# One activation table, a shorter slot-number path, 16-bit token numbers and filler matmuls in the routing of a fused attention and mixture-of-experts kernel

## What was changed

- ScalarE loads one table that holds both the exponential and the logarithm, right behind the sigmoid of the first stage.
- On VectorE three preparing instructions come before the wait for the last logits. The block number of a slot is got in one instruction by a sum that rounds to a multiple of 128, in place of a cast, a shift and a cast; the slot list's cast to integers moves behind `pick`.
- A one-hot right-hand side holds the whole token number in 16-bit floating point, where it held tile and row numbers apart: 31 columns in place of 62. ScalarE makes it in 12 pieces, and GpSimd's half of that work is gone. `token_idx` is one cast in place of two instructions.
- TensorE has 20 filler matmuls ahead of the counting products, 16 behind them, and 8 in place of 12 behind the turning-around.
- SyncE waits for the rows of blocks 0 and 1 before it loads `w1` of expert 1; it used to wait between `w1` and `w2`.
- `copy_block(0, 0)` goes ahead of the eight instructions that work out `last_block`.

```diff
-GROUP = 6
+GROUP = 3
+FLOORED = 1.5 * P * 2 ** 23
...
             for e in range(E):
                 if e == E - LATE:
                     sp.wait_ge(table_ready, 2)
+                if e == 1:
+
+                    for u in range(2):
+                        sp.wait_ge(gathered[u], 16)
                 load_w1(e)
                 sp.wait_ge(w1_in[e], 64)
-                if e == 1:
-
-                    for u in range(2):
-                        sp.wait_ge(gathered[u], 16)
                 load_w2(e)
...
-            pool.wait_ge(route_dve, 2)
-            pool.tensor_tensor(rhs_b[:, :, 0], slot_bh[:], tile_no[:].rearrange("p k t -> p (k t)").unsqueeze(2)
-                               .broadcast_to([P, 2 * NT, NBLK]), ALU.mult).then_inc(route_sums, 1)
...
             act.activation(gate_o[:], gate_o[:], ACT.Sigmoid).then_inc(sigmoids, 1)
 
+            act.preload_act_table_set("natural_log_exp_and_others")
+
...
             act.wait_ge(route_dve, 2)
-            act.activation(rhs_b[:, :, 1], slot_bh[:], ACT.Copy, scale=row_no[:]).then_inc(route_sums, 1)
+            for t in range(NT):
+                act.activation(rhs_b[:, :, t], slot_bh[:, :, t], ACT.Copy, scale=token_no[:, t:t + 1]
+                               ).then_inc(rhs_ready, 1)
...
+            dve.wait_ge(small_in, 32)
+            dve.wait_ge(consts, 9)
+            step(dve.tensor_scalar(seg[:], seg[:], 0.0, None, ALU.is_gt))
+            step(dve.tensor_scalar(iota_ph[:], iota_p[:], -1.0, None, ALU.mult))
+            step(dve.tensor_scalar(iota_b[:], iota_b[:], FLOORED, None, ALU.add))
             dve.wait_ge(logits_done, done(NT - 1))
-            dve.wait_ge(small_in, 32)
-            dve.wait_ge(consts, 10)
-            step(dve.tensor_scalar(seg[:], seg[:], 0.0, None, ALU.is_gt))
-            step(dve.tensor_copy(iota_ph[:], iota_p[:]))
...
-            step(dve.tensor_copy(slot_idx[:], slots[:]))
-
-            step(dve.tensor_scalar(slot_bi[:], slot_idx[:], P.bit_length() - 1, None,
-                                   ALU.logical_shift_right))
-            step(dve.tensor_copy(slot_b[:], slot_bi[:]))
-            step(dve.scalar_tensor_tensor(out=slot_ph[:].rearrange("p (k t) -> p k t", k=2), in0=slot_b[:],
-                                          scalar=-float(P), in1=slots[:], op0=ALU.mult, op1=ALU.add))
+            step(dve.tensor_scalar(slot_b[:], slots[:], 0.5 - P / 2, FLOORED, ALU.add, ALU.add))
+
+            step(dve.scalar_tensor_tensor(out=slot_ph[:].rearrange("p t k -> p k t"), in0=slot_b[:],
+                                          scalar=-FLOORED, in1=slots[:], op0=ALU.add, op1=ALU.subtract))
...
-            for n in range(0, 2 * NT, GROUP):
-                dve.tensor_tensor(pick[:, n:n + GROUP], iota_ph[:].unsqueeze(1).broadcast_to([P, GROUP, P]),
-                                  slot_ph[:, n:n + GROUP].unsqueeze(2).broadcast_to([P, GROUP, P]),
+            for n in range(0, NT, GROUP):
+                dve.tensor_tensor(pick[:, n:n + GROUP].rearrange("p t k s -> p (t k) s"),
+                                  iota_ph[:].unsqueeze(1).broadcast_to([P, 2 * GROUP, P]),
+                                  slot_ph[:, n:n + GROUP].rearrange("p t k -> p (t k)").unsqueeze(2)
+                                  .broadcast_to([P, 2 * GROUP, P]),
                                   ALU.is_equal).then_inc(pick_ready, 1)
+            dve.tensor_copy(slot_idx[:], slots[:])
 
             dve.wait_ge(pick_used, 1)
-            step(dve.tensor_copy(eb[:], ps_r[:, 256 + NBLK:256 + 2 * NBLK]))
-            dve.scalar_tensor_tensor(out=token_idx[:], in0=ps_r[:, 256:256 + NBLK], scalar=float(P), in1=eb[:],
-                                     op0=ALU.mult, op1=ALU.add).then_inc(table_ready, 1)
-
+            dve.tensor_copy(token_idx[:], ps_r[:, 256:256 + NBLK]).then_inc(table_ready, 1)
+
+            step(dve.tensor_scalar(cumb[:], cumb[:], float(P), FLOORED, ALU.mult, ALU.add))
...
             admit(0)
 
+            copy_block(0, 0)
+
...
-            copy_block(0, 0)
             with dve.Fori(0, (NBLK - 1) // 2) as i:
...
-            def keep_warm(n):
+            def keep_warm(n, spare=ps_l):
 
                 for _ in range(n):
-                    pe.matmul(ps_l[:, 384:512], ident[:], ident[:], start=True, stop=True)
+                    pe.matmul(spare[:, 384:512], ident[:], ident[:], start=True, stop=True)
...
+            keep_warm(20, ps_t)
             pe.wait_ge(route_sums, 1)
             pe.wait_ge(turned_copied, 2)
             pe.matmul(before, ones[:], upto[:], start=True, stop=False)
             pe.matmul(before[:, :, 0:NT], tri[:], both[:, :, 1:NT + 1], start=False, stop=True
                       ).then_inc(route_sums, 1)
-            pe.wait_ge(route_sums, 4)
-
-            for n in range(2 * NT):
-                pe.wait_ge(pick_ready, n // GROUP + 1)
-                last = pe.matmul(ps_r[:, 256:256 + 2 * NBLK], pick[:, n],
-                                 rhs_b[:, n].rearrange("p k b -> p (k b)"), start=(n == 0),
-                                 stop=(n == 2 * NT - 1))
+            keep_warm(16, ps_t)
+            for t in range(NT):
+                pe.wait_ge(pick_ready, t // GROUP + 1)
+                pe.wait_ge(rhs_ready, t + 1)
+                for k in range(2):
+                    last = pe.matmul(ps_r[:, 256:256 + NBLK], pick[:, t, k], rhs_b[:, k, t],
+                                     start=(t == 0 and k == 0), stop=(t == NT - 1 and k == 1))
             last.then_inc(pick_used, 1)
 
 
             pe.wait_ge(table_ready, 1)
-            keep_warm(12)
+            keep_warm(8, ps_t)
             pe.wait_ge(table_ready, 2)
```

More of the change, by code:

```diff
@@ L13 @@
 F32 = mybir.dt.float32
-BF16 = mybir.dt.bfloat16
+F16 = mybir.dt.float16
 I32 = mybir.dt.int32
@@ L180, in build @@
         cmp_n = place("cmp_n", [P, E, NT])
-        slot_ph = place("slot_ph", [P, 2 * NT], BF16)
+        slot_ph = place("slot_ph", [P, NT, 2], F16)
         cumb = place("cumb", [P, E])
@@ L184, in build @@
         slot_b = place("slot_b", [P, 2, NT])
-        slot_bi = place("slot_bi", [P, 2, NT], U32)
         iota_b = place("iota_b", [P, NBLK])
@@ L188, in build @@
         eb = place("eb", [P, NBLK])
[L189 to L194, removed]
+        token_no = place("token_no", [P, NT])
+        rhs_b = place("rhs_b", [P, 2, NT, NBLK], F16)
+        pick = place("pick", [P, NT, 2, P], F16)
+        slot_bh = place("slot_bh", [P, 2, NT, NBLK])
+        iota_ph = place("iota_ph", [P, P], F16)
         assert cursor[0] <= w1_at + 98304 - 1152
@@ L270, in build @@
         pick_ready = sem("pick_ready")
+        rhs_ready = sem("rhs_ready")
         pick_used = sem("pick_used")
@@ L389, in _ @@
                     sp.wait_ge(table_ready, 2)
-                load_w1(e)
-                sp.wait_ge(w1_in[e], 64)
                 if e == 1:
@@ L395, in _ @@
                         sp.wait_ge(gathered[u], 16)
+                load_w1(e)
+                sp.wait_ge(w1_in[e], 64)
                 load_w2(e)
@@ L478, in _ @@
                       allow_small_or_imprecise_dtypes=True).then_inc(consts, 1)
-            pool.iota(iota_b[:], pattern=[[1, NBLK]], base=0, channel_multiplier=0,
+            pool.iota(iota_b[:], pattern=[[P, NBLK]], base=0, channel_multiplier=0,
                       allow_small_or_imprecise_dtypes=True).then_inc(consts, 1)
-            pool.iota(tile_no[:], pattern=[[0, 2], [1, NT]], base=0, channel_multiplier=0,
-                      allow_small_or_imprecise_dtypes=True).then_inc(consts, 1)
-            pool.iota(row_no[:], pattern=[[0, 1]], base=0, channel_multiplier=1,
+            pool.iota(token_no[:], pattern=[[P, NT]], base=0, channel_multiplier=1,
                       allow_small_or_imprecise_dtypes=True).then_inc(consts, 1)
@@ L858, in _ @@
-            flat_b = slot_b[:].rearrange("p k t -> p (k t)").unsqueeze(2).broadcast_to([P, 2 * NT, NBLK])
-            dve.tensor_tensor(slot_bh[:], iota_b[:].unsqueeze(1).broadcast_to([P, 2 * NT, NBLK]), flat_b,
-                              ALU.is_equal).then_inc(route_dve, 1)
-            for n in range(0, 2 * NT, GROUP):
-                dve.tensor_tensor(pick[:, n:n + GROUP], iota_ph[:].unsqueeze(1).broadcast_to([P, GROUP, P]),
-                                  slot_ph[:, n:n + GROUP].unsqueeze(2).broadcast_to([P, GROUP, P]),
+            step(dve.tensor_scalar(slot_b[:], slots[:], 0.5 - P / 2, FLOORED, ALU.add, ALU.add))
@@ new lines, in _ @@
+            step(dve.scalar_tensor_tensor(out=slot_ph[:].rearrange("p t k -> p k t"), in0=slot_b[:],
+                                          scalar=-FLOORED, in1=slots[:], op0=ALU.add, op1=ALU.subtract))
+            dve.tensor_tensor(slot_bh[:], iota_b[:].unsqueeze(1).unsqueeze(1).broadcast_to([P, 2, NT, NBLK]),
+                              slot_b[:].unsqueeze(3).broadcast_to([P, 2, NT, NBLK]),
+                              ALU.is_equal).then_inc(route_dve, 1)
+            for n in range(0, NT, GROUP):
```

(1 more changed line is left out.)

## What the kernel has to compute

```python
def _moe_ref(x, w_gate, w_noise, noise, w1, w2):
    N, D = x.shape                                   # 1536, 320
    logits = x @ w_gate                              # 8 experts
    noise_scale = np.log1p(np.exp(x @ w_noise))
    noisy_logits = logits + noise_scale * noise
    top2 = np.argpartition(-noisy_logits, 2, axis=1)[:, :2]
    top2_l = np.take_along_axis(noisy_logits, top2, axis=1)
    top2_l = top2_l - top2_l.max(-1, keepdims=True)
    top2_w = np.exp(top2_l)
    top2_w /= top2_w.sum(-1, keepdims=True) + 1e-09
    for e in range(E):
        for k in range(2):
            mask = top2[:, k] == e
            h = np.maximum(x[mask] @ w1[e], 0.0)
            out[mask] += top2_w[mask, k, None] * (h @ w2[e])
    return out

def reference(...):
    x = _attn_ref(...)        # (1536, 320)
    x = _moe_ref(x, ...)
    return _moe2_ref(x, ...)  # x @ w_in, SoLU, layer norm, @ w_out
```

## Baseline

| | before |
|---|---|
| median of 3 runs | 547.23 us (545.9 to 548.59) |
| profiled execution | 545.34 us, span 543.6 us |
| TensorE matmul busy | 503.4 us, 93% |
| VectorE busy | 229.8 us, 42% |
| ScalarE busy | 133.6 us, 25% |
| GpSimd busy | 131.3 us, 24% |
| chain that ended last, by engine | PE 87%, DVE 6%, issue 2%, DMA 2% |

### Its profile

One profiled execution on the slowest core, in us unless ns is written; L12 is line 12 of the kernel. 1 busy time (PEld: TensorE's weight loads), 2 busy tenths in 40 slices (PEclk: granted clock), 3 DMA queues, 4 the chain that ended last, 5 costly groups with the idle time before them and its releaser, 6 DMA issues.

```text
span 543.6 us, 9910 instructions
## 1 busy us (share of the span) xinstructions
PE 503.4 (93%) x3479; PEld 396.1 (73%) x3480; DVE 229.8 (42%) x470; ACT 133.6 (25%) x281; POOL 131.3 (24%) x126
## 2 busy tenths in 40 slices
PE   2999994279999999999999999999997999999997
PEld 1899994268788887878888787888874566666665
DVE  6398886841212122121212212121207657657663
ACT  3455643001111121111112111111210223323341
POOL 2455440231212112121212212121027213213100
PEclk9999998599999999999999999999998999999999
DMA  6867753666777771111010111101033111211101
GB/s 210 282 203 253 251 163 119 219 194 221 247 236 249 231 249 55 39 41 39 27 53 27 41 39 41 39 27 53 12 122 96 38 36 48 60 36 48 37 13 37
DMA packets 33221, 60.19 MB, mean 111 GB/s; under 512 B 5600, under 2 KB 22336, under 8 KB 33072
## 3 DMA queue, kind: packets, MB, share of 16 engines
q1 hardware_dynamic: 24768, 42.72, 24.3%
q0 software_dynamic: 3136, 10.03, 6.6%
q10 hardware_dynamic: 5296, 7.17, 3.8%
HBM read 49.96 MB, written 9.95 MB: 110 GB/s over the span
## 4 chain that ended last, share of the span: by engine, by line
PE 87%; DVE 6%; issue 2%; DMA 2%; ACT 1%; POOL 1%; DVEq 0%; POOLq 0%; SPq 0%; ACTq 0%
PE ps_y L1191 25%; PE ps_a L1180 10%; PE ps_lr L1180 10%; PE ps_y L1240 10%; PE ps_y L1117 4%; PE ps_lr L1226 4%; PE ps_a L1226 4%; PE ps_lr L1175 3%; PE ps_a L1175 3%; PE ps_t L1147 3%; PE ps_a L1088 2%; PE ps_b L1249 2%; PE ps_lr L1073 2%; PE ps_b L1097 2%; DMA w_sb<-w 1%
## 5 line engine op out<-in xcount | busy, mean ns | idle before, releaser
L899 DVE COPY w_now<-w_sb 128x512 f32 (+1 forms) x62 | 48.5, 823 | 220.9 <-PE ps_lr L1180 109.8
L1191 PE MATMUL ps_y<-w_sb,features 128*128 x496 | 138.7, 433 | 0.6 <-ACT y_sb L621 0.6
L1191 PEld LDWEIGHTS ps_y<-w_sb,features 128*128 128x128 f32 x496 | 91.8, 190 | 35.5 <-issue 1.1
L501 POOL DMA_INDIRECT xg<-x_dram,token_idx x31 | 57.5, 1854 | 214.4 <-PE ps_t L1147 210.2
L1180 PE MATMUL ps_a<-xT,w_now 128*128 128x128 f32 x512 | 61.4, 278 | 0.0
L1180 PEld LDWEIGHTS ps_a<-xT,w_now 128*128 128x128 f32 x512 | 58.4, 192 | 1.9
L1180 PE MATMUL ps_lr<-xT,w_now 128*128 128x128 f32 x480 | 57.6, 278 | 0.0
L1180 PEld LDWEIGHTS ps_lr<-xT,w_now 128*128 128x128 f32 x480 | 54.7, 192 | 1.8
L1240 PE MATMUL ps_y<-wout_sb,hT 128*128 128x320 f32 x192 | 53.8, 433 | 0.9 <-DVE hT L997 0.9
L1240 PEld LDWEIGHTS ps_y<-wout_sb,hT 128*128 128x128 f32 x192 | 35.6, 190 | 15.1 <-issue 1.1
L621 ACT COPY y_sb<-ps_y 128x320 f32<-128x320 f32 x31 | 13.2, 425 | 126.8 <-PE ps_y L1191 126.8
(11 more groups left out here) (175 smaller groups left out, 546.0 us busy)
## 6 DMA issues: line engine op xcount, KB each, us to landing
w_sb<-w SPq DMA_DIRECT2D x8, 1280.0 KB, 6.3
w_sb<-w SPq DMA_DIRECT2D x16, 512.0 KB, 4.5
mb_sb<-m_dram SPq DMA_DIRECT2D x12, 512.0 KB, 5.5
y_dram<-y_sb ACTq DMA_DIRECT2D x31, 160.0 KB, 1.8
kvo_sb<-kvo SPq DMA_DIRECT2D x12, 324.0 KB
qk_sb<-qk SPq DMA_DIRECT2D x24, 160.0 KB
w_sb<-w SPq DMA_DIRECT2D x16, 128.0 KB, 5.4
gate_o<-og ACTq DMA_DIRECT2D x1, 1920.0 KB, 8.4
```

Of the source, the lines that this page charges most:

```text
L501: pool.indirect_dma_start(out=xg[:, b % 2], out_offset=None, in_=x_dram, in_offset=bass.IndirectOffsetOnAxis(ap=token_idx[:, b:b + 1], axis=0)
L899: last = dve.tensor_copy(w1_now[:, tiles], w.rearrange("p o a n -> p (o a) n"))
L1191: last = pe.matmul(ps_y[:, 0:DM], features[:, u, k], w.rearrange("p o n -> p (o n)"), start=(k == 0), stop=(k == FT - 1))
```

## Measured

The edit saved 0.5% of the run time.

The changed kernel took 543.61 us (median of 20 runs, 538.97 to 545.69), the kernel before 545.95 us (median of 20, 542.87 to 548.59). The ratio is 0.995 with a 95% interval of 0.9929 to 0.997: 2.3 us or half a per cent faster.

The account below looks back on a forecast made before the run. TensorE is busy without a gap from about 121 us to the blocks' end, so only block 0's first-layer start, 114.4 us, counts. Savings ahead of it summed to 5.3 us; forecast 541.9 us, range 539.5 to 545.0.

Parts of the forecast that it names:

- The sum up to block 0's first layer: Chain of waits through the routing: all savings together bring block 0's first layer, at 114.4 us, forward by 5.3 us.
- table load ahead of the logarithm: In the routing's chain of waits: the table load before the logarithm goes, saving 1.3 us.
- products at full clock: In the routing: counting and last turning products, at half clock after TensorE idled, give back about 0.7 us if kept busy.
- three VectorE steps in one: In the routing's chain: three short VectorE steps become one, saving 0.4 us.
- first `pick` freed from GpSimd: In the routing: the first `pick`, 2193 ns beside GpSimd's multiply against 948 ns for the others, saves 1.25 us.
- shorter end, up to `token_idx`: Behind the last product of the routing: one VectorE step goes, saving 0.2 us.
- `token_idx` to the first layer: fewer fillers, gather, copy: Behind `token_idx`: eight fillers take about 2 us, not 4.56; gather saves perhaps 0.7; copy 1.0, part of it hidden.
- at the start the moved table load buys nothing: At the kernel's start: moving the table load saves nothing, since the first tile waits for its mask rows anyway.
- kept busy: In the routing: TensorE, kept busy, runs the counting and last turning products at full clock, giving back about 0.7 us.
- the way to the other side: Clock falls despite fillers: both products delayed 2 us each, block 0's first layer about 4 us more; 549 us.
- a gather that meets no load of expert 1: Behind `token_idx`, ahead of block 0: the gather no longer meets expert 1's loads, saving perhaps 0.7 us.
- The slack of expert 1's loads: During the blocks: expert 1's later loads have about 15 us of slack, as experts last three blocks or more of 9.5 us.

## Review

### Why the forecast held, and which of its steps did not

**The outcome.** The kernel became 2.3 us faster (545.95 to 543.61 us), inside the range of 539.5 to 545.0 us and short of the 541.9 us that was named. The main cause of the gain is the shorter chain of waits in the routing, and what kept it at 2.3 us is the clock. The chain up to block 0's first layer became 5.26 us shorter (114.42 to 109.16 us). The first layers of blocks 0 and 1 then ran partly at half clock and took 6.51 and 6.56 us in place of 4.93 us each, 3.21 us back. The difference, 2.05 us, is that of the two profiled spans (543.6 and 541.5 us). With more filler matmuls in TensorE's remaining gaps (between the turning products, behind them, and ahead of block 1) both first layers took 4.94 us again and the kernel 541.29 us, with a mean granted clock of 0.991 to 0.999 in each of seven runs: the clock held back about 2.3 us. The 3.21 us themselves come from one trace of each kernel, and in another trace of the old routing (with only the order of the loads changed) block 1's first layer took 6.52 us. How much such falls cost each kernel on average, no run shows.

**The sum up to block 0's first layer** was 5.3 us, and 5.26 us were measured. Its terms came out so:

| step | forecast us | measured us |
|---|---|---|
| first stage ends sooner | 0 | 0.7 |
| table load ahead of the logarithm | 1.3 | 1.03 |
| products at full clock | 0.7 | 0.3 |
| three VectorE steps in one | 0.4 | 0.4 |
| first `pick` freed from GpSimd | 1.25 | 1.2 |
| shorter end, up to `token_idx` | 0.2 | 0.3 |
| `token_idx` to the first layer: fewer fillers, gather, copy | 1.4 (the rest of its 5.3) | 1.3 |

Each is the difference between the two traces' starts of the same instruction, less what had been won before it. The table load saved less than its 1.28 us, because the last logits' products ran partly at half clock in the changed kernel's trace and took 1.16 us in place of 0.91. The counting products' results came sooner than VectorE wanted them: VectorE was still at the weights of the two choices until 96.12 us, which capped that term at 0.3 us. Behind `token_idx` the forecast had eight fillers of about 2 us at full clock; they took 3.78 us at half clock, but VectorE's copies of the weights lasted until 108.28 us anyway. The total was right partly because such misses cancelled, and the 0.7 us of the first row is luck.

**The step "at the start the moved table load buys nothing".** The first stage's last tile started 0.7 us sooner (87.19 to 86.50 us). In the four traces of kernels with the moved table load it stands at 86.21 to 86.78 us, in the three without it at 87.19 to 89.57 us. But the three without it differ by 2.4 us among themselves, more than the 0.7 us, so no run shows that the table load has a part in it. The Trainium skill, "ScalarE: Activation LUTs", Table sets, says that `natural_log_exp_and_others` holds both functions; the trace agrees, with one load of 1.28 us at 13.30 us and none in the routing.

**The step that failed: "kept busy", TensorE keeps its clock.** The forecast counted the fillers' gain and named the fall of the clock only as the way to the other side, with 4 us for it. The fall came: the granted clock was 0.50 from 104 to 108 us. The 20 and 16 fillers lie ahead of the turning products (the 24 one-hot products that make `token_idx`), not among them. Behind the fillers TensorE waited 1.0 us and then did groups of 0.44 us with pauses of 0.43 us, the clock fell at about 102.3 us, and it was down when the blocks began. In the kernel before the clock had been half too, from 91 to 111 us, but for most of that time TensorE waited anyway, and the twelve fillers of 4.56 us, which did hold up the first turn, ended with the clock at full. So in the trace before the change the slow clock cost little, and in the one after it less time at half clock cost 3.2 us. With the early fillers taken out (and twelve behind the products) the kernel took 543.57 us, the same as with them; put alone into the kernel before they gave 546.48 us against 546.23 us. As placed by this change they bring nothing that these runs can tell.

**The term whose weight was missed: the order of the loads.** Forecast were about 0.7 us for a gather that meets no load of expert 1. From the gather's start to the turn (TensorE's transposing of block 0's rows) it was 4.1 us before and 3.5 us after, which is that size, though the fillers ended close to the turn both times. What the forecast left out is what the old order would have cost on the shorter chain. With the old order put back into the changed kernel it took 545.78 us, 2.2 us more, and block 0's turn began 6.4 us behind its gather's start in place of 3.5. With the new order alone in the kernel before, the time stayed the same (546.03 us against 545.38 us, ratio 0.9996). The cause is the shorter chain: it brings the gather up to 0.3 us behind the load's start, where it had been 3.7 us behind. In other words, an edit that shows no gain by itself protects nearly the whole gain of the others. The Trainium skill, "DMA: Bandwidth & Descriptors", Queues, rings and completion order, says that each DMA engine takes turns between the queues that it has work for. No run here shows how the two transfers were interleaved; the runs show that together they made the rows 3 us late.

**The slack of expert 1's loads** held: the load of the next expert begins at 123.9 us in the changed kernel, so expert 1's are done by then, and TensorE has no gap from block 1's first layer to the end of the blocks.

**The spread of the runs** is the clock in part. Of the changed kernel's 20 runs the seven with a mean granted clock of 0.981 took 543.69 to 545.69 us, the four with 0.990 or more 538.97 to 541.61 us. The Trainium skill, "TensorE: Matmul & The Clock Gate", Part 1, says that in one kernel the number of matmuls that ran at the slow clock differed from run to run. The traces here agree that the place isn't fixed by the kernel alone: with the old routing the clock fell at block 1 in one trace (6.52 us) and not in the other (4.93 us). In the third stage it fell in four of the seven traces, and the span behind block 1's first layer is 416.7 to 417.0 us in those and 415.4 us in the other three. But the clock isn't all: the kernel before ran between 542.9 and 548.1 us at one and the same mean clock of 0.978, and the first stage's last tile started anywhere from 86.21 to 89.57 us at full clock. What moves that, no run shows.

### What to carry to other kernels

When a serial stretch is made shorter, look at what else starts at its end. In this kernel a gather came up against a weight load that it used to miss, and putting it in front of that load was worth 2.2 us only once the stretch was short. Here filler matmuls showed a gain only once they also stood in the pauses up to the first real work: what matters is the clock at which the first critical products run, not the mean clock. Between 84 and 128 us the mean granted clock was 0.77 before and 0.81 after, an estimated 20 and 17 us at half clock. The 20 us cost little while TensorE mostly waited, and the 17 us cost 3.2 us as part of them fell on two first layers.

### What the runs showed of the hardware that was not expected

- A VectorE comparison of two 16-bit operands took 2193 ns while GpSimd did a multiply of 2.08 us (2192 or 2193 ns in all three traces that have the multiply), and 949 ns without it. What the two share, no run shows.
- The clock fell while TensorE worked on the turning products, in groups of 0.44 us with pauses of 0.43 us, and not only behind a long wait; with a filler in each pause it stayed at 1.00 from 98 to 104 us.
- A half-clock stretch can come in the midst of dense products: block 1's products at 119.15 us took 5.40 us in place of 3.77, behind 2.3 us in which TensorE had waited for VectorE's copies. With six fillers in that wait, and the others ahead of it, it did not come. The wait alone doesn't decide it: it is 2.3 us in the other traces too, and in three of them the clock stayed at full there, in the kernel before among them.
- The 20 runs of the changed kernel differed by 6.7 us (538.97 to 545.69 us) with the mean granted clock between 0.981 and 0.997.
